# Four-column counts, with a mask, a fold and a sum, in the serial search for the first five limits

**Profiler page.** How to read it: one execution, slowest core, us unless ns; L and a number is a source line. 1 busy time by engine, 2 the same in 40 slices (tenths; PEclk the granted TensorE clock), 3 DMA queues, 4 the chain that set the end, 5 groups by cost and what they waited for, 6 DMA issues and landing times.

```text
span 1297.3 us, 30051 instructions
## 1 busy us (share of the span) xinstructions
PE 1238.4 (95%) x10052; PEld 1159.4 (89%) x10053; DVE 733.1 (57%) x2027; ACT 335.0 (26%) x830; POOL 512.1 (39%) x531
## 2 busy tenths in 40 slices
PE   8996888899999999999999989999999999999996
PEld 5785888689898889898989989999999999999995
DVE  6968888775868876645454546433433343334332
ACT  0052010332323233333333322222222222222221
POOL 0000022255656564646555624213551333445411
PEclk9997555799999999999999999999999999999998
DMA  9856322132222222222222122212222221322110
GB/s 357 252 175 209 111 87 66 34 114 78 69 75 70 78 73 69 75 74 77 82 65 90 55 78 77 79 49 70 68 80 81 72 70 45 111 77 66 49 45 17
DMA packets 64280, 115.71 MB, mean 89 GB/s; under 512 B 7736, under 2 KB 47681, under 8 KB 64192
## 3 DMA queue, kind: packets, MB, share of 16 engines
q1 hardware_dynamic: 40688, 72.18, 16.8%
q0 software_dynamic: 11808, 31.03, 7.4%
q10 hardware_dynamic: 11696, 11.36, 3.2%
HBM read 81.39 MB, written 34.45 MB: 89 GB/s over the span
## 4 chain that ended last, share of the span: by engine, by line
PE 81%; DVE 11%; DMA 4%; issue 2%; ACT 1%; SPq 0%; POOL 0%; DVEq 0%; ACTq 0%; POOLq 0%
PE bank L1181 23%; PE bank L1183 23%; PE bank L1182 23%; PE bank L987 2%; PE bank L1040 2%; DMA arena<-in_x_rev 2%; PE bank L1057 2%; PE bank L1332 1%; DVE arena L1787 1%; PE bank L978 1%; PE bank L1193 1%; PE bank L1112 1%; DMA spectrum<-arena 1%; DVE hT_low L2085 1%; PE bank L1009 1%
## 5 line engine op out<-in xcount | busy, mean ns | idle before, releaser
L1181 PE MATMUL bank<-weights_high,hT_high 128*128 (+2 forms) x1328 | 388.3, 292 | 0.6 <-DVE hT_low L2412 0.6
L1183 PE MATMUL bank<-weights_high,hT_low 128*128 (+2 forms) x1328 | 378.7, 285 | 0.0
L1182 PE MATMUL bank<-weights_low,hT_high 128*128 (+2 forms) x1328 | 378.2, 285 | 0.0
L1181 PE MATMUL bank<-xT_high,weights_high 128*128 128x256 f32 (+2 forms) x1072 | 333.2, 311 | 2.8 <-DVE xT_low L2078 1.8
L1183 PE MATMUL bank<-xT_high,weights_low 128*128 128x256 f32 (+2 forms) x1072 | 329.5, 307 | 0.0
L1182 PE MATMUL bank<-xT_low,weights_high 128*128 128x256 f32 (+2 forms) x1072 | 328.7, 307 | 0.0
L1181 PEld LDWEIGHTS bank<-weights_high,hT_high 128*128 128x128 f32 x1328 | 250.7, 189 | 1.1 <-issue 0.6
L1183 PEld LDWEIGHTS bank<-weights_high,hT_low 128*128 128x128 f32 x1328 | 250.6, 189 | 0.0
L1182 PEld LDWEIGHTS bank<-weights_low,hT_high 128*128 128x128 f32 x1328 | 250.0, 188 | 0.0
L1181 PEld LDWEIGHTS bank<-xT_high,weights_high 128*128 128x128 f32 x1072 | 203.2, 190 | 17.2 <-DVE hT_low L2085 4.7
L1183 PEld LDWEIGHTS bank<-xT_high,weights_low 128*128 128x128 f32 x1072 | 202.5, 189 | 11.2
(11 more groups left out here) (282 smaller groups left out, 1397.7 us busy)
## 6 DMA issues: line engine op xcount, KB each, us to landing
arena<-middle ACTq DMA_DIRECT2D x43, 258.0 KB
spectrum<-arena SPq DMA_DIRECT2D x39, 256.0 KB, 3.0
arena<-in_w2a_t SPq DMA_DIRECT2D x8, 1024.0 KB, 5.0
raw<-in_w1a SPq DMA_DIRECT2D x8, 1024.0 KB, 5.1
raw<-in_w2a SPq DMA_DIRECT2D x8, 1024.0 KB, 5.6
raw<-in_w1b SPq DMA_DIRECT2D x8, 1024.0 KB, 5.1
raw<-in_w2b SPq DMA_DIRECT2D x8, 1024.0 KB, 5.6
arena<-in_x SPq DMA_DIRECT2D x8, 768.0 KB, 5.7
```

The costliest lines, as they stand in the source:

```text
L1181: pe.matmul(out_, a[0], b[0], start=start, stop=False)
L1182: pe.matmul(out_, a[0], b[1], start=False, stop=False)
L1183: return pe.matmul(out_, a[1], b[0], start=False, stop=stop)
```

**Starting point.**

| | before |
|---|---|
| median of 3 runs | 1298.65 us (1298.57 to 1299.56) |
| the profiled execution's own time | 1299.08 us |
| its span | 1297.3 us |
| TensorE busy | 1238.4 us (95%) |
| VectorE busy | 733.1 us (57%) |

**Computes.**

```python
X = np.fft.fft(np.fft.fft(x, axis=1), axis=2).real   # 9984 tokens x 256
logits = X.reshape(N, D) @ w_gate                    # 8 experts
for idx in np.argsort(-logits.flatten()):
    tok, e = int(idx) // E, int(idx) % E
    if assigned[tok] >= 0 or counts[e] >= cap:       # cap = N // E
        continue
    assigned[tok] = e
    counts[e] += 1
...
out[mask] = np.maximum(x[mask] @ w1[e], 0.0) @ w2[e] # first layer, per expert
# second layer: expert by argmax, weighted by softmax and a sigmoid gate
```

**Patch.** The five serial phases use the routine of the later phases: 20 matmuls per round, each with up to four columns side by side (up to 128 weights columns by 32 moving columns), so that the sums wanted are the four 32x8 blocks on the diagonal. VectorE masks the rest (`spread`), one float32 matmul folds the four blocks of partitions into one, and VectorE sums over the four. The semaphore values count all rounds instead of the later ones alone.

```diff
             def fold_quads(ph, r):
-                pe.wait_ge(s_spread, later_round(ph, r) + 1)
+                pe.wait_ge(s_spread, round_at(ph, r) + 1)
...
             for ph in range(SERIAL):
                 for r in range(rounds(ph)):
-                    above_count(ph, r)
+                    above_quads(ph, r)
+                    fold_quads(ph, r)
                     move(ph, r)
                     gate_parts(ph, r)
...
-                    route_read(s_spread, later_round(ph, r) + 1)
+                    route_read(s_spread, round_at(ph, r) + 1)
...
             def mark_folded(link, ph, r):
-                dve.wait_ge(s_folded, later_round(ph, r) + 1)
+                dve.wait_ge(s_folded, round_at(ph, r) + 1)
...
                     if r:
                         raise_table(link, ph, r)
-                    mark(ph, r)
+                    spread_quads(ph, r)
+                    mark_folded(link, ph, r)
                     step(link, ph, r)
```

**Estimate beforehand.** VectorE's compare and TensorE's late-started counts were taken to bound search rounds together. Adding 0.80 us and gaining 0.25 nets 0.55 over 13 rounds, 7.1 us, less a little from stalls: 6.5 us, so 1305.2 us, range 1302.5 to 1308.5.

**Effect.** Run time went up by 0.81%.

The changed kernel takes 1309.62 us (median of 4 runs, 1309.33 to 1310.50) against 1298.74 us before (median of 4 runs): 10.9 us more, ratio 1.0081 with a 95% interval of 1.0069 to 1.0093. The forecast was 1305.2 us with a range up to 1308.5: the direction was right, the size too small.

The account below looks back on a forecast made before the run.

Parts of the forecast that it names:

- the steps stand in line and cost 0.80 us a round: Serial search: mask 0.18, fold about 0.33, sum 0.17 and three handovers of about 0.04 add 0.80 us per round.
- the compare and TensorE's work end close together in a round: Serial search: VectorE's compare (2.96 us) and TensorE's late-started counts (2.29 us) share the bound; last count ends 0.6 us later.
- The rival, in which TensorE alone held the rounds: Serial search: 13 rounds each gain about 1.3 us and pay 0.8, giving 1292 us; chance of faster 0.05.
- The gain from the shorter count: Serial search: 20 wide matmuls cut the compare-end-to-mask time to 0.45 us from 0.72, a gain of 0.25 us.
- The step that failed: Search start: of 16 rounds, two hide behind TensorE's 6.46 us load wait and the third, held by gates, comes out even.
- 0.6 us off for stalls of VectorE against GpSimd: Serial search: a little time back from VectorE's stalls against GpSimd, lowering the loss from 7.1 to 6.5 us.

**Why the prediction was right in direction and wrong in size.**

The main cause of the loss of 10.9 us is the line of three dependent steps, mask on VectorE, fold on TensorE, sum on VectorE, that the change puts between the count and the mark of every round. It takes 0.81 us in each of 16 rounds, in full. With these steps kept and the counts made narrow again the kernel took 1312.19 us, 13.2 us over the kernel before; so the steps are the cost, and the wide counts win back about 1.7 us of it in the search, from the first compare to the last mark, which took 99.65 us before, 110.74 us with the change and 112.40 us with the steps and narrow counts.

- The forecast that the steps stand in line and cost 0.80 us a round was right for each round that it counted: 0.81 us measured (mask at 156.23, mark at 157.04).
- That the compare and TensorE's work end close together in a round, so that a shorter count can give back little, was right. The rival, in which TensorE alone held the rounds and the time fell to 1292 us, is refuted: TensorE's waits for the compares in the search rose from 10.0 to 24.0 us and the time did not fall.
- The gain from the shorter count was put at 0.25 us in each of 13 rounds, 3.25 us in all. In nine of them it is 0.17 us: the mark started 0.72 us after the compare, the mask starts after 0.55 us. Although each matmul counts four columns, the last chunk's three still take 0.40 us until VectorE can go on. In three rounds it is nothing, since small steps of VectorE's own behind the compare end later than the counts in both kernels. In one it is 0.5 us, because there the mark of the kernel before came 0.4 us late for a cause that the profile does not name. Together this is 2.1 us, and 1.2 us of the error.
- The step that failed is the one that let the first two rounds hide behind 6.46 us in which TensorE was said to wait for a load, and the third come out even. The 6.46 us in the chain of waits are the time of the transfer, from 115.77 to 122.23 us, and not a wait of TensorE. TensorE had no gate parts ahead of the counts of the first two rounds; it made these counts while the load ran, and waited for it only 0.27 us, before its first gate part. Its work in the kernel before:

```profile
114.41 2.56 PE L1057 MATMUL bank<-arena 128*32 128x8 bf16 x78 [6.41 <-DVE arena L1787]
...
118.93 2.57 PE L1057 MATMUL bank<-arena 128*32 128x8 bf16 x78 [1.53 <-DVE arena L1787]
...
122.27 1.89 PE L1040 MATMUL bank<-wgate,arena 128*128 128x16 f32 x8 [0.27 <-DMA arena<-in_w2a_t]
```

VectorE's path through compare, count and mark in these two rounds did not go through the load. From compare to compare the first three rounds took 4.52, 4.61 and 4.83 us before and 5.17, 5.24 and 5.25 us after: 0.65, 0.63 and 0.42 us, 1.7 us in all, where the forecast had nothing. With the first phase alone (four of the 16 rounds) put back as before, the time was 1306.30 us, and the search 2.5 us shorter than with the change in full.
- The forecast took 0.6 us off for stalls of VectorE against GpSimd. Those of the compare did shrink, by 0.3 us (what the compares take beyond 2.96 us fell from 1.4 to 1.1 us over the search), but new ones came. The new mark compares two operands from SBUF where the old one read its counts from PSUM; in three rounds it met an addition of GpSimd and took 0.54 to 0.55 us instead of 0.15, and in three others it took 0.04 to 0.05 us longer, 1.3 us in all. With the sum written to PSUM the long marks were gone and the search was 1.15 us shorter. So the stalls cost 1.0 us more instead of 0.6 us less, 1.6 us of the error.

From the forecast's 6.5 us these three terms lead to 6.5 + 1.2 + 1.7 + 1.6 = 11.0 us; the search grew by 11.1 us and the time by 10.9 us. The terms of the gain and of the stalls are read from one trace of each kernel.

The Trainium skill, "SBUF — State Buffer", section "SBUF: two separate sides", says that VectorE and GpSimd share one pair of ports under an exclusive lock, and that a VectorE operation with two SBUF inputs takes it against a GpSimd operation that reads SBUF. The trace agrees: the mark with two SBUF operands ended 0.03 us after GpSimd's addition, and the mask, with one operand in PSUM, took its usual 0.19 us during it.

**What to carry to other kernels.**

Fewer, wider matmuls are worth only what the engine behind them waits for at the end; here that was 0.17 us of a 0.72 us tail, and the way from VectorE to TensorE and back to VectorE, with three small instructions, cost 0.81 us in every round: about 0.7 us are the instructions and 0.1 us the handovers. A long transfer in the chain of waits is not idle time of the engine that follows it: look up how long that engine waited for it. And a wait hides added work only if the added work's own path goes through it. When a small VectorE step is added beside GpSimd's work, look at where its operands lie: here one of two in PSUM kept it from being held.

**What was unexpected of the hardware.**

A compare of 32x8 elements, 0.15 us by itself, was held for 0.4 us by a GpSimd addition only because its second operand had moved from PSUM to SBUF. And the wide matmuls did not need twice their full-clock time at half clock: with the clock at 0.50 six of them (128 columns of weights, 32 moving columns) take 0.34 us from first start to last end. One alone shows 0.19 us, so the other five come 0.03 us apart; the 20 at full clock, 0.86 us with 0.18 for one, come 0.036 us apart. They are no slower apiece, and the narrow matmuls of the kernel before also come 0.03 us apart at that clock (78 in 2.29 us); so in these counts the number of matmuls set TensorE's time, not their width:

```profile
154.61 0.34 PE L1068 MATMUL bank<-arena 128*128 128x32 bf16 x6 [0.43 <-DVE arena L1788]
```
